# Attention with padded moving columns, loads two chunks ahead and another order of TensorE's passes

## What was changed

The rows of v are laid out and loaded on their own, each head padded from 48 to 64 columns; the state, ps_kv and ps_y have the same slots of 64, and the gate's nine columns lie in a zeroed tile of 128 (which ScalarE fills once), so that these products have 64 or 128 moving columns where they had 48, 96 or 9. SyncE asks for the turned r and k two chunks ahead of the chunk whose rows it loads. TensorE forms all scores of the next chunk first, then the state's addition, the turn, the result from the state, the result from the chunk, and last the gate of the chunk before. VectorE masks the next scores before it sums the state, where it did so at the end of the chunk.

```diff
-        decay = sb("decay", [P, PAIRS, 2 * D])
+        decay = sb("decay", [P, PAIRS, 2, D])
-        rows_in = sb("rows_in", [P, RING, 3, DM])
+        rk_in = sb("rk_in", [P, RING, 2, DM])
+        v_in = sb("v_in", [P, RING, H * SLOT])
-        state = sb("state", [P, 2, PAIRS * 2 * D])
+        state = sb("state", [P, 2, PAIRS, 2, SLOT])
...
+            def turned(i, n):
+                sp.wait_ge(dec_ready, done(i - RING))
+                sp.dma_start(turned_in[:, n].rearrange("p a m -> p (a m)"),
+                             turned_rk[bass.ds(i, 1)].rearrange("i p a q t -> (i p) (a q t)")
+                             ).then_inc(turned_loaded[n], 16)
...
-                    sp.wait_ge(dec_ready, done(i - RING))
-                    sp.dma_start(turned_in[:, n].rearrange("p a m -> p (a m)"),
-                                 turned_rk[bass.ds(i, 1)].rearrange("i p a q t -> (i p) (a q t)")
-                                 ).then_inc(turned_loaded[n], 16)
+                    if c + 2 < NC or ahead:
+                        turned(i + 2, (c + 2) % RING)
                     sp.wait_ge(y_done, done(i - RING))
                     sp.wait_ge(vb_ready, done(i - RING))
                     sp.wait_ge(rk_ready, done(i - RING))
                     sp.wait_ge(kd_ready, done(i - RING))
-                    sp.dma_start(rows_in[:, n].rearrange("p a m -> p (a m)"),
-                                 rows_rkv[bass.ds(i, 1)].rearrange("i p a m -> (i p) (a m)")
+                    sp.dma_start(rk_in[:, n].rearrange("p a m -> p (a m)"),
+                                 rows_rk[bass.ds(i, 1)].rearrange("i p a m -> (i p) (a m)")
+                                 ).then_inc(rows_loaded[n], 16)
+                    sp.dma_start(v_in[:, n], rows_v[bass.ds(i, 1)].rearrange("i p m -> (i p) m")
                                  ).then_inc(rows_loaded[n], 16)
...
+            turned(0, 0)
+            turned(1, 1)
...
+            nc.gpsimd.memset(gate_wide[:], 0.0).then_inc(wide_cleared, 1)
...
+            nc.scalar.activation(gate_wide[:, :, 0:G], gate_w[:], ACT.Copy).then_inc(wide_ready, 1)
...
                     if c + 1 < NC:
+                        masked(b, c + 1)
                         summed(b, c)
+                    else:
+                        with dve.If(b < B - 1):
+                            masked(b + 1, 0)
...
                     if c + 1 < NC:
                         decayed_rows(b, c + 1)
                         bonuses(b, c + 1)
-                        masked(b, c + 1)
...
-                    cols = slice(q * 2 * D, (q + 1) * 2 * D)
+                    cols = slice(q * P, (q + 1) * P)
                     mm = nc.tensor.matmul(ps_kv[:, cols], k_dec[:, c % 2, q, :, :].rearrange("p g d -> p (g d)"),
-                                          rows_in[:, n, 2, cols], start=True, stop=True)
+                                          v_in[:, n, cols], start=True, stop=True)
...
-                        cols = slice(h * D, (h + 1) * D)
-                        mm = nc.tensor.matmul(ps_y[:, cols], att[:, c % 2, g, q * P:(q + 1) * P], rows_in[:, n, 2, cols],
+                        cols = slice(h * SLOT, (h + 1) * SLOT)
+                        mm = nc.tensor.matmul(ps_y[:, cols], att[:, c % 2, g, q * P:(q + 1) * P], v_in[:, n, cols],
...
-                    mm = nc.tensor.matmul(ps_gate[:, bass.ds((i + 2) * G, G)], xT[:, c % 2, j * P:(j + 1) * P],
-                                          gate_w[:, j, :], start=(j == 0), stop=(j == KT - 1))
+                    mm = nc.tensor.matmul(ps_gate[:, bass.ds((i + 2) * G, P)], xT[:, c % 2, j * P:(j + 1) * P],
+                                          gate_wide[:, j, :], start=(j == 0), stop=(j == KT - 1))
...
             def early(b, c):
-                scores(b, c, (0, 1))
-
-            def late(b, c):
-                scores(b, c, (2, 3))
+                scores(b, c, (0, 1, 2, 3))
...
-                    if c > 1:
-                        gate(b, c - 2)
-                    else:
-                        with pe.If(b > 0):
-                            gate(b - 1, NC + c - 2)
                     if c > 0:
                         turn_x(b, c - 1)
                         from_state(b, c)
                     else:
                         with pe.If(b > 0):
                             turn_x(b - 1, NC - 1)
-                    from_chunk(b, c, (0,))
-                    if c + 1 < NC:
-                        late(b, c + 1)
+                    from_chunk(b, c, (0, 1))
+                    if c > 0:
+                        gate(b, c - 1)
                     else:
-                        with pe.If(b < B - 1):
-                            late(b + 1, 0)
-                    from_chunk(b, c, (1,))
-            gate(B - 1, NC - 2)
+                        with pe.If(b > 0):
+                            gate(b - 1, NC - 1)
```

More of the change, by code:

```diff
@@ L29, with build @@
 P = 128
-def build(nc, turned_rk, rows_rkv, w_pieces, w_slots, r, k, v, w, u, w_skip, w_gate, w1, w2, out):
+def build(nc, turned_rk, rows_rk, rows_v, w_pieces, w_slots, r, k, v, w, u, w_skip, w_gate, w1, w2, out):
     B, H, S, D = r.shape
@@ L101, in build @@
         w_slot = sb("w_slot", [P, PAIRS])
+        gate_wide = sb("gate_wide", [P, KT, P])
         w_all = sb("w_all", [1, DM])
@@ L122, in build @@
         v_bonus = sb("v_bonus", [P, 2, DM])
-        state = sb("state", [P, 2, PAIRS * 2 * D])
-        state_sum = sb("state_sum", [P, PAIRS * 2 * D])
+        state = sb("state", [P, 2, PAIRS, 2, SLOT])
+        state_sum = sb("state_sum", [P, PAIRS, 2, D])
         x_out = sb("x_out", [P, 2, DM])
@@ L138, in build @@
         gate_loaded = sem("gate_loaded")
+        wide_cleared = sem("wide_cleared")
+        wide_ready = sem("wide_ready")
         pool_consts = sem("pool_consts")
@@ L190, in store_done, with rows_done @@
             return b * (16 * NC // 2) + 16 * (c // 2 + 1) + 16
+        def rows_done(b, c):
+            return b * (32 * NC // RING) + 32 * (c // RING + 1)
         def w_load_done(b, c):
@@ L196, in heads, with slots @@
             return ap.rearrange("p (q g d) -> p q g d", q=PAIRS, g=2)
+        def slots(ap):
+            return ap[:].rearrange("p (q g d) -> p q g d", q=PAIRS, g=2)[:, :, :, 0:D]
         def per_head(ap):
@@ L205, in _, with batch @@
             sp.dma_start(w_slot[:], w_slots).then_inc(slots_loaded, 16)
-            with sp.Fori(0, B) as b:
+            def turned(i, n):
[3 more added lines that the diff above has]
+                             ).then_inc(turned_loaded[n], 16)
+            def batch(b, ahead):
                 for c in range(NC):
@@ L224, in _ @@
                                  ).then_inc(w_loaded[c % 2], 16)
+            turned(0, 0)
+            turned(1, 1)
+            with sp.Fori(0, B - 1) as b:
+                batch(b, True)
+            batch(B - 1, False)
         @block.gpsimd
@@ L254, in products @@
                 i = b * NC + c
-                pool.wait_ge(rows_loaded[n], load_done(b, c))
+                pool.wait_ge(rows_loaded[n], rows_done(b, c))
                 pool.wait_ge(rku_ready, done(i - 1))
-                nc.gpsimd.tensor_tensor(rk[:], rows_in[:, n, 0], rows_in[:, n, 1], ALU.mult).then_inc(rk_ready, 1)
+                nc.gpsimd.tensor_tensor(rk[:], rk_in[:, n, 0], rk_in[:, n, 1], ALU.mult).then_inc(rk_ready, 1)
                 pool.wait_ge(rk_ready, done(i))
@@ L264, in next_state @@
                 pool.wait_ge(state_read, carried(b, c - 2))
-                nc.gpsimd.tensor_tensor(state[:, (c + 1) % 2, :], state_sum[:], decay[:].rearrange("p q e -> p (q e)"),
-                                        ALU.mult).then_inc(state_ready, 1)
+                nc.gpsimd.tensor_tensor(state[:, (c + 1) % 2, :, :, 0:D], state_sum[:], decay[:], ALU.mult).then_inc(state_ready, 1)
             def low_half(b, c):
@@ L289, in _ @@
             nc.vector.memset(decay[:], 0.0).then_inc(table_step, 1)
+            nc.vector.memset(state[:, :, :, :, D:SLOT].rearrange("p n q g d -> p (n q g) d"), 0.0).then_inc(table_step, 1)
             nc.vector.memset(k_dec[:, :, :, :, D:SLOT].rearrange("p n q g d -> p (n q g) d"), 0.0).then_inc(table_step, 1)
@@ L336, in summed @@
                 if c == 0:
-                    nc.vector.tensor_copy(state_sum[:], ps_kv[:, 0:DM]).then_inc(sum_ready, 1)
+                    nc.vector.tensor_copy(state_sum[:], slots(ps_kv)).then_inc(sum_ready, 1)
                 else:
-                    nc.vector.tensor_tensor(state_sum[:], ps_kv[:, 0:DM], state[:, c % 2, :], ALU.add).then_inc(sum_ready, 1)
+                    nc.vector.tensor_tensor(state_sum[:], slots(ps_kv), state[:, c % 2, :, :, 0:D], ALU.add).then_inc(sum_ready, 1)
             def decayed_rows(b, c):
@@ L343, in decayed_rows @@
                 i = b * NC + c
-                dve.wait_ge(rows_loaded[n], load_done(b, c))
+                dve.wait_ge(rows_loaded[n], rows_done(b, c))
                 dve.wait_ge(y_done, done(i - 2))
```

(50 more changed lines are left out.)

## The program it belongs to

```python
# r, k, v: (4, 8, 768, 48) float32; w, u: (8, 48)
for t in range(S):
    kt, vt, rt = (k[:, :, t], v[:, :, t], r[:, :, t])
    cur = np.einsum('bhd,bhe->bhde', u[None] * kt, vt)
    y[:, :, t] = np.einsum('bhd,bhde->bhe', rt, state + cur)
    state = w[None, :, :, None] * state + np.einsum('bhd,bhe->bhde', kt, vt)
# x = y as (3072, 384)
skip_score = x @ w_skip            # (3072,)
logits = x @ w_gate                # (3072, 8)
# experts: x + gate * relu(x @ w1[e]) @ w2[e] for the tokens with skip_score > 0
# then a dense layer (384 -> 2048 -> 384) on all tokens
```

## Where the time went without the edit

| what | value |
|---|---|
| time, median of 3 runs | 896.59 us (894.18 to 902.47) |
| the profiled execution's own time | 891.37 us |
| its span in the profile | 889.6 us |
| TensorE passes (PE) busy in the span | 816.9 us (92%) |
| weight loads of TensorE (PEld) | 755.0 us (85%) |
| VectorE, ScalarE, GpSimd busy | 540.5, 424.4, 148.1 us |
| mean granted TensorE clock | 0.84 |

### Profiler output for the unedited kernel

One profiled execution on the slowest core, in us unless ns is written; L12 is line 12 of the kernel. 1 busy time (PEld: TensorE's weight loads), 2 busy tenths in 40 slices (PEclk: granted clock), 3 DMA queues, 4 the chain that ended last, 5 costly groups with the idle time before them and its releaser, 6 DMA issues.

```text
span 889.6 us, 12678 instructions
## 1 busy us (share of the span) xinstructions
PE 816.9 (92%) x4462; PEld 755.0 (85%) x4462; DVE 540.5 (61%) x589; ACT 424.4 (48%) x586; POOL 148.1 (17%) x155
## 2 busy tenths in 40 slices
PE   4989999999972699999757999999999999999997
PEld 3989999999972699999746898899889889988986
DVE  6655444445428466767516677667766775776676
ACT  2322223222220454564416866567567656755771
POOL 4644434434411122121200000000000000000000
PEclk8855555555555799999979999999999999999999
DMA  5654445444203476666520000010010010000100
GB/s 184 207 172 154 131 155 158 137 157 146 91 18 120 145 246 205 222 216 217 185 71 1 9 28 32 4 36 0 35 35 0 35 35 0 35 0 1 36 1 35
DMA packets 36826, 82.26 MB, mean 92 GB/s; under 512 B 4042, under 2 KB 22620, under 8 KB 36802
## 3 DMA queue, kind: packets, MB, share of 16 engines
q1 hardware_dynamic: 30096, 70.79, 24.5%
q0 software_dynamic: 2304, 6.23, 2.0%
q10 hardware_dynamic: 4402, 4.93, 1.6%
HBM read 70.21 MB, written 12.58 MB: 93 GB/s over the span
## 4 chain that ended last, share of the span: by engine, by line
PE 43%; DVE 4%; ACT 2%; issue 1%; ACTq 0%; DVEq 0%
PE ps_h L1336 7%; PE ps_h L1337 7%; PE ps_h L1338 7%; PE ps_res L1352 7%; PE ps_res L1353 7%; PE ps_res L1354 7%; PE ps_h L1327 1%; ACT h L1410 1%; DVE n L1464 1%; DVE n L1462 1%; DVE g_lo L1468 1%; ACT e L1414 0%; DVE g_hi L1466 0%; DVE e L1475 0%; DVE n L1479 0%
## 5 line engine op out<-in xcount | busy, mean ns | idle before, releaser
L1352 PE MATMUL ps_res<-both_hi,g_hi 128*128 128x384 f32 x352 | 120.9, 344 | 4.2 <-DVE g_lo L1454 4.2
L1353 PE MATMUL ps_res<-both_lo,g_hi 128*128 128x384 f32 x352 | 120.3, 342 | 0.0
L1354 PE MATMUL ps_res<-both_hi,g_lo 128*128 128x384 f32 x352 | 120.2, 342 | 0.0
L1410 ACT ACTIVATE h<-ps_h 128x512 f32<-128x512 f32 x96 | 56.6, 598 | 129.3 <-PE ps_h L1338 107.9
L443 ACT ACTIVATE v_bonus<-rows_in,bonus 128x48 f32<-128x48 f32 x192 | 45.9, 321 | 151.3 <-DVE x_out L361 124.4
L1336 PE MATMUL ps_h<-x_hi,both_hi 128*128 128x512 f32 x288 | 114.3, 397 | 1.9 <-DVE x_lo L1440 1.4
L1337 PE MATMUL ps_h<-x_lo,both_hi 128*128 128x512 f32 x288 | 114.2, 397 | 0.0
L1338 PE MATMUL ps_h<-x_hi,both_lo 128*128 128x512 f32 x288 | 114.2, 397 | 0.0
L519 PEld LDWEIGHTS ps_y<-rows_in,att 128*128 128x128 f32 x384 | 81.6, 314 | 4.8 <-issue 4.5
L519 PE MATMUL ps_y<-rows_in,att 128*128 128x48 f32 x384 | 85.2, 393 | 0.0
L1479 DVE SCALAR_TENSOR_TENSOR n<-e 128x2048 f32<-128x2048 f32 x24 | 55.0, 2292 | 45.6 <-ACT e L1414 45.6
(11 more groups left out here) (173 smaller groups left out, 1690.2 us busy)
## 6 DMA issues: line engine op xcount, KB each, us to landing
w_in<-in_moe_w SPq DMA_DIRECT2D x18, 1536.0 KB, 6.8
rows_in<-in_rows_rkv SPq DMA_DIRECT2D x24, 576.0 KB, 4.4
turned_in<-in_turned_rk SPq DMA_DIRECT2D x24, 512.0 KB, 3.5
w_stage<-in_w_pieces SPq DMA_DIRECT2D x24, 256.0 KB, 2.7
x_rows<-x_out ACTq DMA_DIRECT2D x24, 192.0 KB, 4.0
x<-x_rows SPq DMA_DIRECT2D x6, 768.0 KB, 4.6
out_rows<-res SPq DMA_DIRECT2D x24, 192.0 KB, 1.9
x_tok<-x_rows,rows_from POOLq DMA_INDIRECT x20, 4.7
```

The source lines that it names most:

```text
L1352: nc.tensor.matmul(dst, g_hi[:, q % 2, f, toks], wout_hi[:, at, :], start=lead, stop=False)
L1353: nc.tensor.matmul(dst, g_hi[:, q % 2, f, toks], wout_lo[:, at, :], start=False, stop=False)
L1354: mm = nc.tensor.matmul(dst, g_lo[:, q % 2, f, toks], wout_hi[:, at, :], start=False, stop=end)
L1410: nc.scalar.activation(h2[:, q % 2, f, :], ps_h2[f][:], ACT.Copy).then_inc(h2_ready[f], 1)
```

## Measured

Faster: a run takes 11.3% less time than it did.

The kernel after the change takes 797.49 us, the median of 4 runs (796.12 to 798.02). The kernel before took 899.53 us beside it (894.18 to 902.56, 4 runs). The ratio is 0.8869, 95% interval [0.8816, 0.8922]: faster by 11%. Every ratio here is estimated from the fast runs of both kernels alone, so it need not equal the quotient of the medians. The profiled executions took 797.97 us (span 796.2) after and 891.37 us (span 889.6) before.

A forecast was written before the change was run, and what follows sets the result against it. TensorE's passes at half clock were taken to bound the attention. Full clock saves 101 us from 44 to 262 us, 15 us are given back to transfers, VectorE and GpSimd: 896.6 - 86 gives 811 us, range 797 to 842.

The forecast's parts named there:

- What bounds the stage: Attention, first 262 us: TensorE's passes bound it at half clock, 196 ns each against 105 ns at full clock.
- a 2.80 us wait for the load of the turned r and k: Attention: TensorE's clock fell after this idle time behind kT and never rose; loads two chunks ahead relieve it.
- The price of the columns: Attention: padding to 64 or 128 columns costs under 0.2 us per chunk at half clock, 5 us in all.
- The sum: Attention from 44 to 262 us: 101 us less at full clock, 15 us given back, so 86 us off 896.6.
- the first term: Attention from 44 to 262 us: 1112 passes take 117 us at 105 ns instead of 218 us, 101 us less.
- The term given back: Attention: 15 us returned because transfers, VectorE and GpSimd come close to a chunk period under 6 us.
- The strongest way to the other side: Attention: clock stays half despite padding, columns add some 5 us and mask waits as much: 906 us; slower over 1%, 0.03.

## Looking back

### Why the prediction was right, and where a step of it was not

The main cause: TensorE bounded the attention before the change, and it ran there at half clock for good after one wait. With the change the clock falls less and comes back after a fall: it is low for some 3 us after 30 us, where it was low for 216. So the attention ends 95.8 us earlier (the last gate pass starts at 165.7 us in place of 261.5). The rest of the kernel took 2.4 us longer, and the whole spans differ by 93.4 us.

**What bounds the stage.** The prediction said that TensorE's passes bound it and that the clock, not the work, was at stake. That holds. Before, TensorE issued 204 passes from 60 to 100 us at a granted clock of 0.50, the 1.2 GHz level, busy for all 40 us; after, 348 at 0.96, nearly all at the 2.4 GHz level. The Trainium skill, "TensorE: Matmul & The Clock Gate", section "What's actually happening", lists the same two levels and gives the higher one to a busy engine; the two levels agree with this trace, but here an engine that the profile shows as busy without a gap stayed at the lower one for over 200 us, so busy time in the profile is not what decides, and the measurement stands.

**Why the clock is high.** The prediction said that it fell because of a 2.80 us wait for the load of the turned r and k, and put the earlier loads first among the reasons for the gain. The wait was real, but as the reason for the gain this step failed. With the earlier loads alone the kernel took 826.17 to 902.32 us in four runs, median 891.18, beside 893.65 before. The wait was gone, and the profiled run, the quickest of the four, kept its clock until 124 us; then it lost it after a wait of 0.69 us and did not regain it in the attention. What matters is whether the passes that follow a wait bring the clock back. Padding alone did it, with a wait of 3.40 us left in (824.07 us), and so did the new order with 48, 96 and 9 moving columns and the old loads (824.66 us). The three parts do not add up: each of these two is worth about 70 us alone, and the order is worth under 1 us, less than the runs scatter, where padding and loads are there (798.21 us without it, 797.49 with it).

**What padding does beside that.** The low stretches are shorter with it. The kernel with 48, 96 and 9 moving columns, but the new order and loads, was at the lower clock for 43 us after 30 us, in four stretches of 3 to 20 us; the kernel after was for 3 us, in one. The former took 808.39 us, 11 us more. Padding does not make every recovery quick: padding alone had six low stretches, of 3 to 14 us, 33 us in all. The price of the columns was foreseen as small, 5 us in all at half clock. It is: an unhindered chunk in the new order at full clock takes 5.86 us with them (32.37 to 38.23 us) and 5.73 us without (76.60 to 82.33), 0.13 us per chunk or 3 us in all.

**What the earlier loads do.** Beside padding and the new order they are worth about 17 us (814.68 us without them, 797.49 with them). TensorE waits 19.7 us for the decayed, turned k (kT) without them and 5.0 us with them, and its clock is low for 20 us after 30 us in place of 3. How the 17 us divide between the two is not shown.

**The sum.** The prediction let the stretch from 44 us to the end of the attention take 117 us at full clock, for 1112 passes of 105 ns, and 15 us of waits: 132 us. The measured stretch took 121.6 us (from the fifth chunk's state addition at 44.1 us to the start of the last gate pass at 165.7). What was mis-sized is mainly the first term. The stretch holds 1061 passes after the change, not 1112, in part because the prediction counted the 4 us ahead of that addition as passes, though 2.80 us of them were the wait. At the pace of an unhindered chunk, 20 x 5.86 us = 117.2 us; less 4.0 us for the four chunks without that addition, 2.7 us for three without the old state's passes and 2.2 us for two sets of scores outside the stretch, and 1.0 us more for the last chunk's turn and gate behind the loop: 109.3 us, or 103 ns per pass. That is 8 us less than 117. The term given back was nearly right: the stretch took 12 us over the unhindered time, where the prediction said 15. So the attention ended 95.8 us earlier, where the prediction had 86, and the rest of the kernel took back 2.4 us. Some 5 us of the distance are the start: the prediction subtracted from the median of 896.6 us, while the profiled run took 891.37, and the runs of the kernel before lie anywhere between 889 and 903 us. The measured 797.49 us lies at the very edge of the range of 797 to 842 us; that it is still inside is luck, with the first term 8 us off.

**What it gave back, and to whom.** The prediction gave time back to transfers, VectorE and GpSimd. VectorE is the one that is now full: busy for 38.57 of 40 us, where it was 18.64. Part of that is not more work but longer instructions: its product of k's rows with the powers (k_dec) had a median of 546 ns before and has 1350 ns now. GpSimd was busy for 31.71 of those 40 us and 16.83 before, so the two overlap more. The Trainium skill, "VectorE: DVE Perf Modes", section "Two Vector instructions with no wait between them", says that an operation with two inputs in SBUF reads one of them through an interface that VectorE shares with GpSimd. The longer k_dec, whose inputs both lie in SBUF, agrees with that. In the kernel before, all 19 k_dec with no GpSimd instruction beside them took 0.54 or 0.55 us, and the three that took 1.35 to 1.62 us had one beside them all the time; but two of the short ones overlapped with GpSimd too, as did six in the kernel after. No run took GpSimd's work away to test it. Transfers still hold GpSimd up: it waits 18.0 us from 30 to 160 us for the rows. Whether that costs the kernel time is not shown.

**The strongest way to the other side**, that the clock stays at half in spite of the padding (906 us), did not come about in any of the runs with padding or with the new order.

What stays open: which columns do it, those of v and the state or those of the gate, was not tried apart. Nor is it settled what in the new order helps, the run of sixteen score passes or the gate's place away from between the state's addition and the turn; both moved together. The new order was measured only with the padded layout beside it (rows of v loaded on their own, slots of 64 columns), so a share of that layout in its 70 us is not excluded.

### What to carry to other kernels

If TensorE is busy without a gap and its granted clock is 0.50, the question is not which wait made it fall but why it does not rise again. Look in the trace for the stretches in which it did rise, and try to make every round look like them: wider moving operands where they cost little (0.13 us per chunk here), passes gathered in one run, and the sparse ones (nine columns here) last. Which of these does it was not settled here. Parts of such a change can be worth 70 us alone and under 1 us beside the others, so try them alone before adding up their gains. Where the runs of one kernel spread over 9%, one profile does not stand for them; look for whether the clock falls at a different point in each.

### What the runs showed of the hardware

- The clock fell after short waits: two of 0.62 and 1.12 us within three microseconds in the kernel after with 48, 96 and 9 moving columns, one of 0.69 us in the kernel with the earlier loads alone, and one of 1.03 us in the kernel after. Yet in the kernel after, a wait of 0.69 us at 50.7 us passed without a fall.
- With 48, 96 and 9 moving columns in the old order, TensorE stayed at the 1.2 GHz level for over 200 us, at 40.00 of 40 us busy from 60 to 100 us. With the same columns and the new order it came back after 3 to 24 us, but for one fall 9 us ahead of the end of the attention. With padded columns it came back after 3 to 7 us, and once after 14 us.
- A float32 pass of this kernel costs nearly the same whatever its columns: six gate passes took 0.82 us from their start to that of the next group with 128 columns (36.32 to 37.14) and 0.73 us with nine (74.78 to 75.51 in the kernel after with 48, 96 and 9), both at full clock.
- The mean granted clock on record does not always go with the time: in one set of seven runs of the kernel before, three show 0.977 with 901.59 to 903.22 us, the other four 0.833 to 0.844 with 890.14 to 894.85 us. The windows of a trace, with the pass durations beside them, are the surer reading.
